# Chunked attention on quarters of the TensorE array, with its state kept in PSUM

### What does this kernel compute?

```python
# r, k, v, w: (4, 8, 768, 48), u: (8, 48)
state = np.zeros((B, H, D, D))
for t in range(S):
    cur = np.einsum('bhd,bhe->bhde', u[None] * k_t, v_t)
    y[:, :, t] = np.einsum('bhd,bhde->bhe', r_t, state + cur)
    state = w_t[:, :, :, None] * state + np.einsum('bhd,bhe->bhde', k_t, v_t)
x = y as (3072, 384)
x = moe(x); out = moe2(x)
```

### What was edited?

Heads are reordered in v's output and in the weights behind it, on the host. The state product and the diagonal product become eight matmuls on 64x64 quarters of the array instead of four on the full array, so `state`, its two copies and `bones` go away. The state stays in UP: ScalarE writes the scaled state back there, and TensorE accumulates the next update onto it, in place of VectorE's addition. VectorE's step is reordered: masks (in two halves by pairs), keys of the chunk two ahead, the sum y, decays of the chunk three ahead, diagonal of the next chunk, leading scan of the chunk two ahead. GpSimd's r*k runs four chunks ahead, in two halves. YP and DP share two PSUM banks.

```diff
-        AT = [psum[:, 0, :], psum[:, 1, :]]
-        YP = psum[:, 2, :]
+        ATS = psum[:, 0:2, :]
+        YP, DP = psum[:, 2:4, 0:2 * P], psum[:, 2:4, 2 * P:4 * P]
...
-        DP = psum[:, 6, :]
...
# GpSimd
             def step(b, c, more):
+                n = b * CH + c
+                if more >= 4:
+                    far = after(*after(*after(*after(b, c))))
+                    loaded(pool, *far)
+                    free(pool, dp_done, n + 4, SLOTS)
+                    ready(pool, kd_done, n + 2)
+                    products(*far, 0)
+                    ready(pool, dp_done, n + 1)
+                    products(*far, 1)
                 if more >= 2:
                     scaled(*after(*after(b, c)))
-                if more >= 3:
-                    products(*after(*after(*after(b, c))))
...
# VectorE
             def step(b, c, more):
                 n, s, q = b * CH + c, c % SLOTS, c % 2
 
                 free(dve, y_done, n, 2)
-                for i, (at_done, mask_done) in enumerate(((at0_done, mask0_done), (at1_done, mask1_done))):
...
+                ready(dve, at_done, n)
+                for x, mask_done in enumerate((mask0_done, mask1_done)):
+                    nc.vector.tensor_tensor(att[q].rearrange("p (a i) t -> p i a t", i=2)[:, :, 2 * x:2 * x + 2, :],
+                                            ATS[:, :, 2 * x * P:2 * x * P + 2 * P].rearrange("p i (a t) -> p i a t", a=2),
+                                            tri[:].rearrange("p (o r t) -> p o r t", o=1, r=1).to_broadcast([P, 2, 2, P]),
                                             ALU.mult).then_inc(mask_done, 1)
 
-                ready(dve, dp_done, n)
-                free(dve, yT_done, n, 1)
-                nc.vector.tensor_tensor(dvT.rearrange("p a t -> p (a t)"), DP, vT_raw[s].rearrange("p a t -> p (a t)"),
-                                        ALU.mult).then_inc(dv_done, 1)
-
-                if 0 < c < CH - 1:
-                    ready(dve, u_done, update(b, c))
-                    ready(dve, st_done, update(b, c - 1))
-                    nc.vector.tensor_tensor(stmp, UP, sc[q], ALU.add).then_inc(stmp_done, 1)
+                if more >= 2:
+                    keys(*after(*after(b, c)))
                 ready(dve, y_done, n)
                 ready(dve, dv_done, n)
                 free(dve, xp_done, n, 2)
-                nc.vector.tensor_tensor(y_T[q].rearrange("p a t -> p (a t)"), YP, dvT.rearrange("p a t -> p (a t)"),
-                                        ALU.add).then_inc(yT_done, 1)
-                if more >= 2:
+                nc.vector.tensor_tensor(y_T[q], YP, dvT, ALU.add).then_inc(yT_done, 1)
+                if more >= 3:
                     if c:
                         ready(dve, st_done, update(b, c - 1))
-                    front(*after(*after(b, c)))
+                    decays(*after(*after(*after(b, c))))
+                if more >= 1:
+                    diagonal(*after(b, c))
+                if more >= 2:
+                    leading(*after(*after(b, c)))
...
# ScalarE
                     for i in range(PAIRS):
-                        ins = nc.scalar.activation(sc[1 - q][:, i, :], src[:, i, :], ACT.Copy, scale=rest[1 - q][:, i, 0:1])
+                        ins = nc.scalar.activation(sc[1 - q][:, i, :], UP[:, i, :], ACT.Copy, scale=rest[(c + 1) % 3][:, i, 0:1])
                     ins.then_inc(st_done, 1)
-                    ready(act, st_done, update(b, c))
-                    free(act, y_done, n, 1)
-                    for h in range(2):
-                        half = slice(HP2 * h, HP2 * h + HP2)
-                        ins = nc.scalar.copy(state[1 - q][half, :, half], sc[1 - q][half])
-                    ins.then_inc(bd_done, 1)
+                    if c < CH - 2:
+
+                        ready(act, st_done, update(b, c))
+                        nc.scalar.copy(UP, sc[1 - q]).then_inc(back_done, 1)
...
# TensorE
+            def by_quadrant(dst, weights, moving, last):
+
+                for j in range(2):
+                    for y in range(2):
+                        for x in range(2):
+                            rows, outs, i = slice(HP2 * x, HP2 * x + HP2), slice(HP2 * y, HP2 * y + HP2), 2 * j + y
+                            ins = pe.matmul(dst[outs, x, j * P:(j + 1) * P], weights[rows, i, :], moving[rows, i, :],
+                                            start=(j == 0), stop=last and j == 1, skip_group_check=True)
+                return ins
 
             def diagonal(b, c):
 
                 n = b * CH + c
                 ready(pe, rk_done, n)
                 free(pe, dv_done, n, 1)
-                for i in range(PAIRS):
-                    ins = pe.matmul(DP[:, i * P:(i + 1) * P], u_sum[:, i, :], rk[c % 3][:, i, :], start=True, stop=True)
-                ins.then_inc(dp_done, 1)
+                free(pe, yT_done, n, 1)
+                pe.sem_inc(pe_turns, 1)
+                by_quadrant(DP, u_sum, rk[c % SLOTS], True).then_inc(dp_done, 1)
 
             def step(b, c, more):
                 n, s, q = b * CH + c, c % SLOTS, c % 2
                 loaded(pe, b, c)
                 free(pe, yT_done, n, 1)
+                ready(pe, dv_done, n)
                 if c:
 
-                    ready(pe, bd_done, update(b, c - 1))
+                    ready(pe, st_done, update(b, c - 1))
                     ready(pe, rp_done, n)
-                    for i in range(PAIRS):
-                        pe.matmul(YP[:, i * P:(i + 1) * P], state[q][:, i, :], r_raw[s][:, i, :],
-                                  start=(i == 0), stop=False, skip_group_check=True)
+                    pe.sem_inc(pe_turns, 1)
+                    by_quadrant(YP, sc[q], r_raw[s], False)
                 if c < CH - 1:
 
                     ready(pe, ktok_done, update(b, c))
-                    free(pe, st_done, update(b, c), 1)
+                    if c:
+                        ready(pe, back_done, b * (CH - 2) + c - 1)
+                    else:
+                        free(pe, st_done, update(b, c), 1)
                     for h in range(H):
                         i, half = h // 2, slice(HP2 * (h % 2), HP2 * (h % 2) + HP2)
                         ins = pe.matmul(UP[half, i, :], k_tok[:, i, half], v_sb[s][:, h * HP2:(h + 1) * HP2],
-                                        start=True, stop=True, skip_group_check=True)
+                                        start=(c == 0 and i == 0), stop=True, skip_group_check=True)
                     ins.then_inc(u_done, 1)
-                ready(pe, mask0_done, n)
-                ready(pe, mask1_done, n)
-                for h in range(H):
-                    i, half = h // 2, slice(HP2 * (h % 2), HP2 * (h % 2) + HP2)
-                    ins = pe.matmul(YP[half, i * P:(i + 1) * P], v_sb[s][:, h * HP2:(h + 1) * HP2], att[q][:, h, :],
-                                    start=(c == 0), stop=(h == H - 1), skip_group_check=True)
+                for j, mask_done in enumerate((mask0_done, mask1_done)):
+                    ready(pe, mask_done, n)
+                    for x in range(2):
+                        for y in range(2):
+                            h, outs = 4 * j + 2 * y + x, slice(HP2 * y, HP2 * y + HP2)
+                            ins = pe.matmul(YP[outs, x, j * P:(j + 1) * P], v_sb[s][:, h * HP2:(h + 1) * HP2], att[q][:, h, :],
+                                            start=(c == 0), stop=(j == 1), skip_group_check=True)
                 ins.then_inc(y_done, 1)
                 if more:
                     scores(*after(b, c))
+                    diagonal(*after(b, c))
                     transpose_k(*after(b, c))
...
-                if more:
-                    diagonal(*after(b, c))
```

More of the change, by code:

```diff
@@ L42 @@
 EW = 2 * D + GW
-FILLED = 9 + 2 + 1 + 4
+FILLED = 7 + 2 + 1 + 4
 SHAPED = FILLED + 3
-CONSTS = SHAPED + 4
+CONSTS = SHAPED + 2
+HEADS = (0, 2, 4, 6, 1, 3, 5, 7)
 LEAD = 6
@@ L130, in build @@
         v_sb = [x[:, RL - H * HP2:RL] for x in raw]
-        rest = a.ring(2, PAIRS, Q)
+        rest = a.ring(3, PAIRS, Q)
         lead = a.ring(2, PAIRS, Q)
         last1 = a.take(PAIRS, Q)
-        linit = a.take(PAIRS, Q)
+        linit = a.ring(2, PAIRS, Q)
         k_tok = a.take(PAIRS, P)
         att = a.ring(2, H, P)
-        state = a.ring(2, PAIRS, P)
         sc = a.ring(2, PAIRS, HP2)
[L140 to L143, removed]
+        rk = a.ring(SLOTS, PAIRS, P)
+        dvT = a.take(2, 2 * P)
+        y_T = a.ring(2, 2, 2 * P)
         y_sb = a.ring(RAW, DM)
-        bones = a.take(P)
         u_d = a.take(PAIRS)
-        u_sum = a.take(PAIRS, P)
+        u_sum = a.take(PAIRS, HP2)
         ew = a.take(PAIRS, EW)
-        AT = [psum[:, 0, :], psum[:, 1, :]]
-        YP = psum[:, 2, :]
+        ATS = psum[:, 0:2, :]
+        YP, DP = psum[:, 2:4, 0:2 * P], psum[:, 2:4, 2 * P:4 * P]
         UP = psum[:, 4, 0:PAIRS * HP2].rearrange("p (a b) -> p a b", a=PAIRS)
         KP = psum[:, 5, :]
-        DP = psum[:, 6, :]
```

(138 more changed lines are left out.)

### What did one profiled run look like?

One profiled execution on the slowest core, in us unless ns is written; L12 is line 12 of the kernel. 1 busy time (PEld: TensorE's weight loads), 2 busy tenths in 40 slices (PEclk: granted clock), 3 DMA queues, 4 the chain that ended last, 5 costly groups with the idle time before them and its releaser, 6 DMA issues.

```text
span 767.0 us, 12900 instructions
## 1 busy us (share of the span) xinstructions
PE 695.4 (91%) x4554; PEld 611.6 (80%) x4554; DVE 427.3 (56%) x619; ACT 299.9 (39%) x546; POOL 114.9 (15%) x144
## 2 busy tenths in 40 slices
PE   1999998962599999993999999999999999999997
PEld 1888888862599999992888888888888888888885
DVE  5799999978476677763655433343343334334332
ACT  0434343431255555552554433333343333334332
POOL 6233334310322222232000000000000000000000
PEclk9999999995599999997999999999999999999999
DMA  8787777214355556635431200020020002001001
GB/s 334 273 281 278 278 276 280 85 63 164 124 201 203 197 215 233 233 121 175 121 86 62 82 0 0 0 82 0 0 82 0 0 13 69 0 0 41 1 1 41
DMA packets 27047, 90.04 MB, mean 117 GB/s; under 512 B 3590, under 2 KB 12842, under 8 KB 21776
## 3 DMA queue, kind: packets, MB, share of 16 engines
q1 hardware_dynamic: 17232, 74.03, 27.2%
q10 hardware_dynamic: 7456, 9.46, 3.4%
q0 software_dynamic: 2336, 6.26, 2.3%
HBM read 73.25 MB, written 17.30 MB: 118 GB/s over the span
## 4 chain that ended last, share of the span: by engine, by line
PE 74%; DVE 5%; issue 1%; DMA 1%; ACT 0%; POOL 0%; POOLq 0%; DVEq 0%; ACTq 0%; SPq 0%
PE psum L987 23%; PE psum L989 23%; PE psum L988 23%; PE psum L1022 1%; PE psum L983 1%; PE psum L940 1%; DVE attention L549 1%; PE psum L971 1%; DVE attention L531 1%; DMA last<-xb_dram 1%; DMA experts<-xa_dram,from_col 1%; DVE attention L540 0%; PE psum L950 0%; DMA xb_dram<-experts,to_col 0%; DVE logits L606 0%
## 5 line engine op out<-in xcount | busy, mean ns | idle before, releaser
L731 DVE SCALAR_TENSOR_TENSOR last<-last,psum 128x512 f32<-128x512 f32 x96 | 66.0, 688 | 156.3 <-ACT last L855 156.3
L855 ACT ACTIVATE last<-psum,three 128x512 f32<-128x512 f32 x96 | 66.2, 689 | 153.9 <-PE psum L989 153.9
L987 PE MATMUL psum<-xT_hi,wm_hi 128*128 128x512 f32 x288 | 112.4, 390 | 1.6 <-DVE xT_lo L716 1.6
L987 PE MATMUL psum<-g_hi,wm_hi 128*128 128x512 f32 x288 | 112.5, 391 | 0.0
L989 PE MATMUL psum<-g_hi,wm_lo 128*128 128x512 f32 x288 | 112.1, 389 | 0.0
L988 PE MATMUL psum<-xT_lo,wm_hi 128*128 128x512 f32 x288 | 112.1, 389 | 0.0
L989 PE MATMUL psum<-xT_hi,wm_lo 128*128 128x512 f32 x288 | 112.1, 389 | 0.0
L988 PE MATMUL psum<-g_lo,wm_hi 128*128 128x512 f32 x288 | 112.0, 389 | 0.0
L735 DVE TENSOR_TENSOR g_lo<-last,g_hi 128x512 fp32r<-128x512 f32 x96 | 66.5, 693 | 67.3 <-ACT g_hi L858 67.3
L858 ACT CAST g_hi<-last 128x512 fp32r<-128x512 f32 x96 | 59.7, 622 | 74.7 <-DVE last L731 74.7
L987 PEld LDWEIGHTS psum<-xT_hi,wm_hi 128*128 128x128 f32 x288 | 54.1, 188 | 14.0 <-issue 2.9
(11 more groups left out here) (135 smaller groups left out, 1130.0 us busy)
## 6 DMA issues: line engine op xcount, KB each, us to landing
experts<-w_in_dram SPq DMA_DIRECT2D x17, 1536.0 KB, 6.4
attention<-wrkv_dram SPq DMA_DIRECT2D x24, 1024.0 KB, 5.5
attention<-wrkv_dram SPq DMA_DIRECT2D x24, 260.0 KB, 2.8
last<-wm_in_dram SPq DMA_DIRECT2D x16, 384.0 KB, 3.3
xa_dram<-attention ACTq DMA_DIRECT2D x24, 192.0 KB, 2.9
xb_dram<-attention ACTq DMA_DIRECT2D x24, 192.0 KB, 3.2
last<-xb_dram SPq DMA_DIRECT2D x6, 768.0 KB, 5.4
out_dram<-last SPq DMA_DIRECT2D x6, 768.0 KB, 3.9
```

Of the source, the lines that this page charges most:

```text
L731: nc.vector.scalar_tensor_tensor(out=g6[i], in0=rel[i], scalar=6.0, in1=FP[i], op0=ALU.min, op1=ALU.mult).then_inc(g6_done, 1)
L855: nc.scalar.activation(rel[i], FP[i], ACT.Relu, bias=three[:, 0:1]).then_inc(rel_done, 1)
L987: pe.matmul(dst, a_hi, b_hi, start=first, stop=False)
```

### How fast was the old version?

| What | Value |
|---|---|
| Median of 3 runs | 769.16 us |
| Time of the profiled execution | 768.75 us |
| Span of its trace | 767.0 us |
| TensorE busy, of the span | 91% |
| VectorE busy | 56% |
| ScalarE busy | 39% |
| GpSimd busy | 15% |

### Did it help?

The kernel now needs 0.99% less time.

The kernel after takes 762.1 us (median of 6 runs, 759.58 to 764.22) against 769.51 us for the kernel before beside it: a ratio of 0.9901, 95% interval 0.9877 to 0.9926, or 7.4 us less. Two executions far from all others are left out of every ratio: one of 1018.02 us of the kernel before, and one of 1764.07 us of the kernel with GpSimd's product in one piece, whose median of 771.34 us would be 770.68 us without it.

A forecast was written before the change was run, and what follows sets the result against it. VectorE and TensorE, both nearly full, were taken to bound the attention chunk: 6.23 - 0.41 - 0.35 + 0.15 = 5.62 us in the middle. Savings of 16 x 0.6 + 8 x 0.25 = 11.6 us gave 757 us, range 750 to 765.

The forecast's parts named there:

- The addition as a term of its own: Attention, VectorE: the state addition leaves its time, 0.41 us in each of 16 of 24 chunks.
- The wait left before the sum: Attention, VectorE: of 0.35 us waiting for the value products, 0.15 us stay, as products start after the first mask half.
- Quarters of the array: Attention, TensorE: if four quarters run side by side, state and diagonal products take about 0.7 us each.
- TensorE had to get shorter for the period to fall: Attention: VectorE and TensorE are both nearly full, so both need shorter work; TensorE would need some 5.3 us a chunk.
- The loop through the shared banks: Attention: y, sum, diagonal product, diagonal times v, state product, y form a loop; VectorE's backward scan covers TensorE's part, nothing counted.
- The start: Start of the kernel: it gains or loses a microsecond at most.
- After the attention: The 600 us behind the attention stage: they should only start earlier.

### Why was the prediction right, and which step of it failed?

The forecast was 757 us (750 to 765), and the kernel took 762.1 us: the direction and the range held, while the gain was 7.4 us and not 12. The main cause of the gain is that TensorE starts the value products after the first of two mask halves, so that VectorE can start its sum 2.02 us after the masks begin instead of 2.54 us. Two runs show it: the kernel before with this alone took 761.02 us (0.9896 of before, 0.9867 to 0.9925), and the kernel after with this alone undone took 774.35 us, more than before. On top of the halves, the rest of the change (quarters, state in PSUM, VectorE's order and GpSimd's halves) adds nothing that these runs can tell from zero (0.9901 against 0.9896); without the halves it costs 5 us.

**The addition as a term of its own.** This is the step that failed: the forecast counted the 0.41 us of the state addition as leaving VectorE's time, and next to it 0.35 us of waiting, less 0.15 us that stay; for the first and last chunks of a sequence, which had no addition, it allowed 0.25 us. But the addition lay inside the time in which VectorE had to wait for the value products anyway. The trace before says so: the chunks without it waited 0.68 us for the sum in place of 0.35 and took the same 6.24 us. Put back into the kernel after, an addition of that size cost 0.13 us per middle chunk, and the kernel took 762.42 us. What shortened was one span, masks to sum, by 0.52 us in middle and edge chunks alike. So the forecast was too high for a middle chunk (0.61 us) and too low for an edge chunk, and the two errors partly cancel: its 11.6 us for 24 chunks lie near 24 times the measured mean of 0.47 us, which is luck. That mean is below 0.52 us because eight of 19 chunks took 5.82 us rather than 5.72, with about 0.1 us more of idle time before VectorE's reciprocal; what causes that is open. The gain fell short of 12 us elsewhere: by 1.78 us at the start, and by 1.7 us between the 9.13 us of the logits and the 7.4 us of the medians.

**The wait left before the sum.** The forecast said that the products would start after the first mask half and that 0.15 us of waiting would remain; 0.13 us a chunk were measured (2.3 us before 18 sums). This step was right, and it was the one that mattered, though the forecast had hung it between two others.

**Quarters of the array.** They do overlap: the eight matmuls take 0.60 us to the next product's start, and their sixteen records 0.67 us, against 1.08 us for the eight full-width records before; 0.7 us was forecast. The Trainium skill (TensorEngine Tiling (Array Packing), section Tiling Modes) describes 64x64 as four tiles that can run in parallel; the trace agrees. (The row of 1.08 us that the forecast calls the state product is the diagonal product, L913; the state product, L925, took 1.06 us, which changes nothing.) TensorE was busy for 5.38 us a chunk (102.27 us in 19), and 5.3 us was forecast. But that TensorE had to get shorter for the period to fall was wrong: with full-width products, the halves alone brought the mean chunk to 5.81 us. In the new order TensorE is near its limit: with the diagonal product issued twice, 0.44 us more work a chunk, the kernel took 766.66 us.

**The loop through the shared banks.** Nothing was counted for it, rightly: in the profile after, the idle time before VectorE's diagonal is 0.0 us for 18 of them in the middle of the stage.

**The start.** At most a microsecond was allowed; 1.78 us were lost. TensorE's records stayed about twice as long until some 29 us (23 us before), and the first step took 7.89 us. With one scan moved ahead there it took 5.91 us, in one execution; since it took 6.63 to 8.14 us in other kernels with the order unchanged, how much of the loss that order makes is not shown.

**GpSimd, which the forecast left out.** Its product of 1.27 us ran beside VectorE work that reads PSUM before. In the new order the same product in one piece meets the backward scan, which then takes 1.75 us instead of 1.22; the kernel after with it in one piece took 771.34 us. The two halves are the price of the new order, not a gain of their own.

**After the attention.** The logits came 9.13 us earlier, and 7.4 us of that show in the medians; the forecast had the 600 us behind the attention only start earlier. In the profiled execution the last stage took 2.8 us longer, because it ran at a granted clock of 0.50 for 10.4 us instead of 2.9 us. The times on record sort by their mean granted clock: at 0.966 or 0.967 the kernel after took 759.58 and 760.05 us and the kernel before 766.87 to 769.76 us (21 executions beside the experiments); at 0.960 to 0.964 they took 761.21 to 764.22 us (four) and 770.11 to 772.34 us (eight). At a like clock the gain is thus 8 to 9 us. The kernel after met the lower clock in four of six executions, the kernel before in eight of 29; whether the change causes that is open.

### What carries over to other kernels?

Before you count an instruction as saved, see whether its engine then waits for something else: an instruction that stands before a wait can be free, and chunks that lack it but take as long are the proof. Look first for a producer and a consumer that hand over whole results and could hand over halves: here masks by pairs and one moved wait gave 8 us, and the rewrite around them nothing more that could be measured. When work moves in time, check what it now runs beside.

### What did the hardware show?

- GpSimd and VectorE hold each other up when both work from on-chip memory other than PSUM: a scan that started with 0.61 us of a GpSimd product to go took 1.70 us in place of 1.22, while a sum with one input in PSUM kept its 0.69 us. In the kernel before, at 10.70 us, a GpSimd product that started 0.13 us behind a scan took 2.14 us in place of 1.27. The Trainium skill (SBUF — State Buffer, section SBUF: two separate sides) says that the two engines take a shared pair of ports as an exclusive lock for a whole instruction, where VectorE has two inputs in that memory. The 0.48 us that the scan lost come near the 0.61 us that it would lose by that rule.
- Four 64x64 quarters working at once in f32: eight matmuls of 128 columns in 0.60 us, and a second set right behind in 0.44 us more.
- In the first 29 us of the kernel after, TensorE's records took up to twice their usual time (2.08 us for sixteen, later 1.16 us), although the windows view gives a granted clock of 1.00 there. That 1.00 is no reading: the trace's list of granted clocks begins at 29.39 us, and at 23.37 us in the kernel before, just where the records become short in each. At the start of a kernel the length of the records tells more than the clock row.
